# Sums of the second matrix's blocks made in the upward tiles and kept in DRAM

### What does this kernel compute?

```python
# x: 2304 x 512, w_in: 512 x 2048, w_out: 2048 x 512, s and b: one number each, all float32
def _moe2_ref(x, w_in, w_out, s, b):
    h = x @ w_in
    r = np.maximum(h, 0.0)
    g = s * (r * r) + b
    return (g @ w_out).astype(np.float32)
```

### What was edited?

The block sums of w_out are made in eight of the upward steps, one pair at a time. Each pair's four blocks are loaded into a buffer of their own, summed in place by VectorE and stored to a new scratch in DRAM (512 KB a pair). Later each pair's weights are loaded as three raw blocks and four ready sums. The sums of g for groups 0, 1 and 2 are made inside upward steps 18, 20 and 21, for groups 1 and 2 in buffers of their own; the loads of the groups and of the upward weights, the last stores, and VectorE's last squares and scalings change places in the order.

The diff, cut to its core:

```diff
-RIGHT = {1: 0, 2: 1, 3: 2, 5: 3, 6: 4, 7: 5, 4: 6}
+RIGHT = {1: 0, 2: 1, 3: 2, 5: 3, 7: 4, 4: 5, 6: 6}
...
 W_SUMS_AT = {(i - 3, "c"): i for i in range(3, PAIRS)}
-W_SUMS_AT.update({(i + 10, "c"): i for i in range(PAIRS, PAIRS + 5)})
...
+IN_STEPS = 5
+for _k in range(PAIRS, PAIRS + IN_STEPS):
+    W_RAW_HIGH_AT[_k + 10, "c"] = W_SUM_HIGH_AT[_k + 10, "d"] = _k
+    W_RAW_LOW_AT[_k + 10, "c"] = _k
+    W_SUM_LOW_AT[_k + 11, "b" if _k > PAIRS else "c"] = _k
+W_EARLY_AT = [(6, "c"), (9, "c"), (10, "c"), (11, "c"), (12, "c"), (13, "c"), (14, "c"), (17, "c")]
+G_SUMS_AT = {(18, "b"): 0, (20, "c"): 1, (21, "c"): 2}
+G_RAW_HIGH_AT, G_SUM_HIGH_AT = {(18, "b"): 0, (23, "c"): 1}, {(18, "c"): 0, (23, "c"): 1}
+G_RAW_LOW_AT, G_SUM_LOW_AT = {(18, "c"): 0, (23, "c"): 1}, {(19, "b"): 0, (23, "c"): 1}
...
+    w_sums_d = nc.dram_tensor("w2_out_sums", (PAIRS, P, 4 * 2 * P), F32).ap()
...
+        w_early = place("w2_early", REST - 1024, [P, 4, 2 * P])
+        early = {1: place("g2_early_1", REST - 1024, [P, 4, GROUP, P]),
+                 2: place("g2_early_2", REST + 36864, [P, 4, GROUP, P])}
...
-                        blocks = [block_of(0, 0), block_of(1, 0), block_of(1, 1), block_of(0, 1)]
-                        targets = [wc_f[i][:, m, 1] for m in range(3)] + [w_fourth[:, k % 2]]
+                        blocks = [block_of(0, 0), block_of(1, 0), block_of(1, 1),
+                                  w_sums_d[i].rearrange("p (m k) -> p m k", m=4)]
+                        targets = [wc_f[i][:, m, 1] for m in range(3)] + [wc_f[i][:, 3:SEVEN, 1]]
...
+                def load_early(i):
+                    if i == 0:
+                        sp.wait_ge(w2_summed, 4 * PAIRS)
+                    else:
+                        sp.wait_ge(early_stored, 16 * i)
+                    for n in range(2):
+                        sp.dma_start(w_early[:, 2 * n:2 * n + 2], w_out_v[1][2 * i + n].rearrange(
+                            "p (d k) -> p d k", d=2)).then_inc(early_loaded, 16)
+                def store_early(i):
+                    sp.wait_ge(early_summed, 4 * i + 4)
+                    sp.dma_start(w_sums_d[i].rearrange("p (m k) -> p m k", m=4), w_early[:]).then_inc(early_stored, 16)
...
+                def early_sums(i):
+                    ve.wait_ge(early_loaded, 32 * i + 32)
+                    b11, b12, b21, b22 = (w_early[:, m] for m in range(4))
+                    ve.tensor_tensor(b11, b12, b11, ALU.subtract).then_inc(early_summed, 1)
+                    ve.tensor_tensor(b12, b22, b12, ALU.subtract).then_inc(early_summed, 1)
+                    ve.wait_ge(early_summed, 4 * i + 1)
+                    ve.tensor_tensor(b22, b22, b11, ALU.subtract).then_inc(early_summed, 1)
+                    ve.wait_ge(early_summed, 4 * i + 3)
+                    ve.tensor_tensor(b21, b21, b22, ALU.subtract).then_inc(early_summed, 1)
...
-                g_sums(1)
                 make_c12(STEPS - 1)
-                g_low_raw(1)
+                g_low_raw(2)
                 make_c22(STEPS - 1)
-                g_low_sums(1)
-                square_even(STEPS - 1)
-                scale_odd(STEPS - 2)
-                for g in range(2, GROUPS2):
-                    if g in (3, 4):
-                        w_sums(2 * PAIRS - 3 + (g - 3))
-                        w_low_raw(2 * PAIRS - 3 + (g - 3))
-                        w_low_sums(2 * PAIRS - 3 + (g - 3))
-                    if g == 4:
-                        w_sums(2 * PAIRS - 1)
-                        w_low_raw(2 * PAIRS - 1)
-                        w_low_sums(2 * PAIRS - 1)
+                g_low_sums(2)
+                g_sums(3)
+                w_low_raw(PAIRS + IN_STEPS)
+                w_low_sums(PAIRS + IN_STEPS)
+                g_low_raw(3)
+                g_low_sums(3)
+                for k in range(PAIRS + IN_STEPS + 1, 2 * PAIRS):
+                    w_low_raw(k)
+                    w_low_sums(k)
+                for g in range(4, GROUPS2):
                     if g >= 7 and g % NG == NG - 1:
                         make_y(g // NG - 1)
                     g_sums(g)
                     g_low_raw(g)
                     g_low_sums(g)
-                    if g == 2:
+                    if g == 4:
+                        square_even(STEPS - 1)
+                        scale_odd(STEPS - 2)
                         scale_odd(STEPS - 1)
```

More of the change, by code:

```diff
@@ L172 @@
 W_SUMS_AT = {(i - 3, "c"): i for i in range(3, PAIRS)}
-W_SUMS_AT.update({(i + 10, "c"): i for i in range(PAIRS, PAIRS + 5)})
 W_RAW_HIGH_AT = {(i - 3, "d"): i for i in range(3, PAIRS)}
[L175 to L178, removed]
+W_SUM_HIGH_AT = {(i - 3, "d"): i for i in range(3, PAIRS)}
+W_RAW_LOW_AT = {(i - 2, "b"): i for i in range(3, PAIRS)}
+W_SUM_LOW_AT = {(i - 2, "c"): i for i in range(3, PAIRS)}
+IN_STEPS = 5
[7 more added lines that the diff above has]
+G_RAW_LOW_AT, G_SUM_LOW_AT = {(18, "c"): 0, (23, "c"): 1}, {(19, "b"): 0, (23, "c"): 1}
 W_OVER = [((i + 1) * SEVEN * 4 * P - 1) // (16 * P) for i in range(PAIRS)]
@@ L271, in attention_moe @@
         w_fourth = place("w2_fourth", REST, [P, 2, 2 * P])
-        x_fourth = place("x2_fourth", REST + 2048, [P, CH, TH])
-        p5_kept = place("p5_kept", REST + 2048, [P, 2, TH])
+        x_fourth = place("x2_fourth", REST + 3072, [P, CH, TH])
+        p5_kept = place("p5_kept", REST + 3072, [P, 2, TH])
         p53_kept = place("p53_kept", REST + 78336, [P, TH])
         p1_kept = place("p1_kept", REST + 79872, [P, TH])
+        w_early = place("w2_early", REST - 1024, [P, 4, 2 * P])
+        early = {1: place("g2_early_1", REST - 1024, [P, 4, GROUP, P]),
+                 2: place("g2_early_2", REST + 36864, [P, 4, GROUP, P])}
         xs_f = place("x2_raw", REST + 6144, [P, XSLOTS, 2, CH, TH])
@@ L445, in attention_moe @@
         w2_summed = sem("w2_summed")
+        early_loaded, early_summed, early_stored = (sem(f"w2_early_{what}") for what in ("loaded", "summed", "stored"))
         w2_raw_high, w2_sum_high = sem("w2_raw_high"), sem("w2_sum_high")
@@ L482, in x_factor, with sums_of, slot_free @@
                     6: x_sum[:, 1], 7: x_block(t, 0, 1), 4: x_sum[:, 2]}[r]
+        def sums_of(g):
+            return early[g][:] if g in early else gs_f[g % GSLOTS][:, 3:SEVEN, 1]
+        def slot_free(eng, g):
+            if g == 1:
+                eng.wait_ge(p1_done, STEPS)
+            elif g == 2:
+                eng.wait_ge(p6_done, STEPS)
+            elif g == 3:
+                eng.wait_ge(p4_done, STEPS)
+            elif g:
+                eng.wait_ge(*groups_used(g - GSLOTS))
         def pair_of(k):
@@ L812, in load_factors @@
                         sp.wait_ge(p5_done, 1)
-                    if k >= 2:
+                    if k >= PAIRS:
+                        sp.wait_ge(early_stored, 16 * (i + 1))
+                    elif k >= 2:
                         sp.wait_ge(w2_summed, 4 * (k - 1))
@@ L868, in _ @@
                 store_x2(N1 - 2)
-                for k in range(PAIRS - 2):
+                for k in range(PAIRS - 3):
                     load_factors(k)
                 store_x2(N1 - 1)
-                load_factors(PAIRS - 2)
                 for n in range(STEPS):
+                    if 1 <= n <= 3:
+                        load_factors(PAIRS - 4 + n)
                     if n == 1:
                         load_x2(1)
[L876 to L880, removed]
-                        store_odd(n - 2)
-                    if 0 <= n - 1:
-                        store_even(n - 1)
-                    if n == STEPS - PAIRS + 1:
-                        load_group(0)
+                    if n == PAIRS + 2:
+                        load_x2(2)
+                    if n >= 2:
+                        store_odd(n - 2)
+                    if (n - 1, "c") in W_EARLY_AT and W_EARLY_AT.index((n - 1, "c")) + 1 < len(W_EARLY_AT):
+                        load_early(W_EARLY_AT.index((n - 1, "c")) + 1)
+                    if n == 17:
+                        load_group(0)
+                    if n >= 1:
+                        store_even(n - 1)
+                    if n == 5:
+                        load_early(0)
+                    if (n, "c") in W_EARLY_AT:
+                        store_early(W_EARLY_AT.index((n, "c")))
+                    if n in (18, 19):
+                        load_group(n - 17)
                     if n > STEPS - PAIRS:
                         load_factors(n - 1 - STEPS + 2 * PAIRS)
-                    if n == STEPS - 2:
-                        load_group(1)
-                load_group(2)
+                load_group(3)
+                load_factors(2 * PAIRS - 1)
+                load_group(4)
+                load_group(5)
+                load_group(6)
+                store_odd(STEPS - 2)
                 store_even(STEPS - 1)
-                store_odd(STEPS - 2)
-                load_group(3)
                 store_odd(STEPS - 1)
-                load_factors(2 * PAIRS - 1)
```

(86 more changed lines are left out.)

### What did one profiled run look like?

How to read it: one execution, slowest core, us unless ns; L and a number is a source line. 1 busy time by engine, 2 the same in 40 slices (tenths; PEclk the granted TensorE clock), 3 DMA queues, 4 the chain that set the end, 5 groups by cost and what they waited for, 6 DMA issues and landing times.

```text
span 892.4 us, 17644 instructions
## 1 busy us (share of the span) xinstructions
PE 878.4 (98%) x6633; PEld 870.2 (98%) x6633; DVE 611.6 (69%) x1284; ACT 456.6 (51%) x1102; POOL 349.4 (39%) x348
## 2 busy tenths in 40 slices
PE   9999999999999999999999999999999979999998
PEld 8999999999999999999999999999999979999998
DVE  6677447657466376475565767755778899999983
ACT  6776443534535445435345556765778553444430
POOL 7888378878777597596651000000000000000000
PEclk9999999999999999999999999999999989999999
DMA  7764462442523422423004216242255634444431
GB/s 207 200 188 143 99 158 65 115 130 56 125 77 85 122 73 70 126 74 76 28 1 144 73 58 235 107 178 107 111 188 184 211 101 141 142 142 140 140 119 48
DMA packets 115412, 106.74 MB, mean 120 GB/s; under 512 B 40576, under 2 KB 98432, under 8 KB 115328
## 3 DMA queue, kind: packets, MB, share of 16 engines
q1 hardware_dynamic: 115168, 105.47, 40.2%
q10 hardware_dynamic: 160, 0.15, 0.0%
HBM read 71.63 MB, written 33.95 MB: 118 GB/s over the span
## 4 chain that ended last, share of the span: by engine, by line
PE 86%; DVE 5%; DMA 3%; POOL 2%; issue 2%; SPq 1%; ACT 1%; ACTq 0%; DVEq 0%; POOLq 0%
PE pY L1129 21%; PE pH L1124 19%; PE pY L1253 9%; PE pY L1224 7%; PE pH L1253 4%; PE pH L1224 4%; PE pO L1224 3%; PE pS L939 3%; PE pO L1253 3%; PE pS L1224 3%; PE pS L1253 2%; PE pS L942 1%; PE pH L1090 1%; PE pO L1009 1%; DMA g_loaded<-g_scratch 1%
## 5 line engine op out<-in xcount | busy, mean ns | idle before, releaser
L1129 PE MATMUL pY<-g_hl,w_hl 128*128 128x288 f32 x1536 | 234.9, 298 | 0.0
L1124 PE MATMUL pH<-x_hl,w_hl 128*128 128x288 f32 x1428 | 212.7, 297 | 0.0
L1129 PEld LDWEIGHTS pY<-g_hl,w_hl 128*128 128x128 f32 x1536 | 211.5, 189 | 1.0 <-issue 0.2
L1124 PEld LDWEIGHTS pH<-x_hl,w_hl 128*128 128x128 f32 x1428 | 196.4, 189 | 0.2 <-DVE act L1734 0.2
L508 POOL TENSOR_TENSOR g_hl<-act,g_hl 128x288 fp32r<-128x288 f32 x112 | 90.7, 810 | 96.9 <-ACT g_hl L1291 96.9
L1734 DVE SCALAR_TENSOR_TENSOR act<-act,pH 128x288 f32<-128x288 f32 x128 | 57.3, 449 | 70.9 <-ACT act L1345 69.7
L1253 PE MATMUL pY<-w_hl,g_hl 128*128 128x256 f32 x720 | 98.1, 284 | 5.3 <-DVE w_hl L508 5.3
L1291 ACT ACTIVATE g_hl<-act 128x288 fp32r<-128x288 f32 x128 | 56.8, 444 | 88.8 <-DVE act L1734 88.7
L1345 ACT ACTIVATE act<-pH 128x288 f32<-128x288 f32 x128 | 52.8, 414 | 89.9 <-PE pH L1124 80.3
L1253 PEld LDWEIGHTS pY<-w_hl,g_hl 128*128 128x128 f32 x720 | 91.8, 193 | 5.7 <-issue 5.7
L2270 POOL TENSOR_TENSOR weighted<-p_rows,v_loc 128x896 f32<-128x896 f32 x54 | 91.3, 1692 | 5.0 <-issue 2.9
(11 more groups left out here) (227 smaller groups left out, 1514.3 us busy)
## 6 DMA issues: line engine op xcount, KB each, us to landing
g_loaded<-g_scratch SPq DMA_DIRECT2D x36, 512.0 KB, 3.7
vd_f<-vp SPq DMA_DIRECT2D x64, 144.0 KB
g_scratch<-g_even SPq DMA_DIRECT2D x24, 384.0 KB, 2.5
g_scratch<-g_odd SPq DMA_DIRECT2D x24, 384.0 KB, 2.5
qk_f<-qk SPq DMA_DIRECT2D x31, 292.0 KB, 3.5
v_loc<-vp SPq DMA_DIRECT2D x24, 240.0 KB, 4.8
score_bands<-act SPq DMA_DIRECT2D x42, 114.8 KB, 2.3
x_scratch<-y_sb SPq DMA_DIRECT2D x8, 576.0 KB, 3.6
```

What stands on the lines that cost most here:

```text
L1124: last = pe.matmul(pH[:, f % 2, 0:T1], w_in(wp, f)[:, c, :], x1[:, par, mp, c, :], start=c + n == 0, stop=c == C - 1 and n == 2)
L1129: last = pe.matmul(pY[:, c, 0:T1], w_out(wp, f)[:, c * P:(c + 1) * P], g_hl[:, f % RING, mp, 0:T1], start=f + n == 0, stop=f == NF - 1 and ...
```

### How fast was the old version?

| what | us |
|---|---|
| median of 3 runs | 893.41 |
| the profiled execution, its own time | 894.2 |
| its span in the profile | 892.4 |
| TensorE matmuls busy | 878.4 (98%) |
| VectorE busy | 611.6 (69%) |
| ScalarE busy | 456.6 (51%) |
| GpSimd busy | 349.4 (39%) |

### What happened to the run time?

New time over old: 0.997, so close to no change.

| what | before | after |
|---|---|---|
| median of 18 runs, us | 893.56 (892.88 to 894.66) | 891.49 (889.66 to 893.52) |
| the profiled execution's span, us | 892.4 | 889.9 |
| TensorE matmuls busy, us | 878.4 | 879.8 |
| moved by DMA, MB | 106.7 | 118.3 |

The ratio is 0.997 (95% interval 0.9959 to 0.998). The kernel is faster by 2.1 us, 0.2% and clear of the noise, where 7.6 us was forecast. The single times are spread over 3.9 us after and 1.8 before.

What follows compares the result with a forecast made beforehand. TensorE, busy 98% of the span, was taken to bound the kernel. The sum was 893.4 - 7.7 + 0.5 - 0.3 = 885.9; the forecast was 885.8 us, range 883.0 to 889.5.

Steps and rivals of the forecast that it cites:

- The late sums of the downward weights make TensorE wait at the transition: Upward-to-downward transition: taking sums of pairs 13 to 15 out removes 5.3 + 0.4 + 2.0 = 7.7 us.
- 710 and 713: Transition: the splits for pairs 14 and 15 should end near 710 and 713 us, before TensorE wants them.
- The early sums in the upward steps cost 0.5 us: Upward steps of 7.3 us: eight pairs' sums, 1.7 us each, enter them; 0.5 us charged.
- about 1.5 us of slack for a late VectorE: Upward steps: TensorE has about 1.5 us of slack for a late VectorE, hence only 0.5 us charged.
- the strongest way to a slower kernel: Steps 9 to 14, 18 to 23: store, load, sums outlast a step; 12 us lost, 898 us; slower 0.07.
- The waits for g_even of 1.4 us shrink by 0.3 us: TensorE's 1.4 us of g_even waits may shrink, as the first group's sums wait there for their load; 0.3 us counted.

### Why was the prediction wrong?

**The main cause.** The change won what it was made for and lost most of it in the upward steps. It brought a chain into them: the sums of a pair are stored, the store must land before the next pair's blocks are loaded into the same buffer, the load must land before the next sums. The chain takes 7.7 to 8.7 us a pair and a step takes 7.28, with six pairs in six successive steps; and in the second of those steps a 1.5 MB load of the third token tile runs. VectorE stood 5.7 us in its fixed order in front of one pair's sums, TensorE 3.2 us behind it, and the clock then stood at 0.50 for a while: 6.1 us. With nothing changed but the steps in which the pairs are summed, so that no sums are due in the step where the tile's load runs and no more than two pairs are in a row, the kernel took 885.3 us in place of 891.5. A pair's load still took over 7 us behind the tile's load there, but VectorE no longer waited for it. The 6.2 us are about the size of the miss (891.5 against 885.8 forecast), and they show the cause. That 885.3 lies so near to the forecast is in part luck: the sum had left out gains of 1.7 us and 1.1 us (told below), and losses of 1.5 us, for this kernel still has 2.0 us of waits where 0.5 was charged.

Point by point:

- *The late sums of the downward weights make TensorE wait at the transition; without them 5.3 us of waits, 0.4 of an issue gap and 2.0 of a slow clock go.* Right, in mechanism and size: 23 matmuls in 5 us became 44, the clock stayed at 1.00, and VectorE kept up from there to the end. The splits of the last two pairs were done by 719.3 us, where 710 and 713 had been named; 5.8 us of that is the later end of the upward steps, and TensorE did not wait for them.
- *The early sums in the upward steps cost 0.5 us, because TensorE has about 1.5 us of slack for a late VectorE.* This step failed. The slack itself is about as taken. Waits of VectorE for these loads of 2.2 and 2.3 us cost TensorE nothing, and those of 2.90, 3.10, 5.71 and 5.95 us cost it 0.37, 0.57, 3.19 and 3.42, each 2.5 us less (only where VectorE also summed the new token tile did a wait of 2.43 us cost 0.99); of these 2.5 us VectorE would have stood idle for 1.1 us anyway, which leaves 1.4. But I took each load as landing in its usual time, and did not lay the chain beside the step: store about 2.7 us, load about 3.2, sums 1.7, and issue between, against 7.28. I had named this very chain as the strongest way to a slower kernel and gave it 0.07, with nothing but the hope of its landing times against it. In the change the chain cost 3.4 us of waits and 2.9 us of clock, 6.3 us against 0.5; the late weights, the last point here, cost 1.8 us more.
- *What I did not see: a large load in the same queue.* The tile's load stood in the code, outside the diff. Moving it behind the pair's load won nothing (891.4 us), since it then delayed the following store; cutting it to a quarter of its bytes won 3.0 us (888.5). The Trainium skill, DMA: Bandwidth & Descriptors, section Queues, rings and completion order, says that on each DMA engine descriptors are consumed in ring order. By that rule whatever is issued soon after the 1.5 MB waits for it to drain, and the trace agrees: the tile's load landed 8.8 us after its issue, and the two parts of the pair's load, issued 2.6 us behind it, landed with a median of 7.4 us, against 3.2 us for their kind over the whole kernel. The order is not all of it, since with the pair's load ahead of the tile's the two parts still had a median of 4.1 us.
- *The waits for g_even of 1.4 us shrink by 0.3 us.* They went wholly; new ones of the same name took their place. The old one of 1.1 us stood behind the first group's sums at the end of step 17, where VectorE waited 3.7 us for their load; now the load goes out earlier and the sums come later.
- *Not in the sum: 1.7 us from the order of the upward weights' loads.* I put no term for it. In the trace before, the queue held the stores of the first steps behind a load that was waiting, VectorE waited 3.4 us for one of these stores and TensorE 1.7 us behind it; with the loads in the new order alone the kernel before took 891.9 us in place of 893.7.
- *The late place of the first downward weights.* In the change they stand in the queue behind the 512 KB store of the last early sums, and TensorE waits 0.9 us twice. With the loads of these weights put ahead of that store, on top of the spaced steps, the kernel took 883.5 us in place of 885.3; the single times of the two overlap, but TensorE's waits fell from 2.0 to 0.2 us. I had looked at VectorE's load in those steps, not at the queue.

With the spaced steps and that swap the profile has 0.2 us of TensorE waits left from 480 us on. The account of traces then reads 10.8 us of waits and slow clock before (1.7 + 1.4 + 5.3 + 0.4 + 2.0) and 0.2 after; the spans of the two traces differ by 11.3 us and the medians by 10.0. What stays open: how much of the 6.1 us each of the two causes, the bytes of the tile's load and the chain's own period, takes in a single run. They add to each other in the wait of one step. With a quarter of the tile's bytes the time was 888.5 us, 3.0 us below the change and 3.2 above the spaced steps, but a quarter of the bytes was still there.

### What carries over to other kernels?

When work is moved from a bottleneck into idle time, lay its whole chain (store, landing, load, landing, work) beside the period in which it must repeat, and leave room for the largest transfer of that stretch; idle shares of an engine say nothing about this. A load that an in-order engine waits for turns its own lateness into everybody's, and moving the neighbour in the queue only passes the delay to the next link. In an in-order queue of transfers look, for each entry that waits or is large, at what stands behind it: two such places were worth about 1.7 us each here, one in the kernel before and one that the change brought in.

### What did the runs show of the hardware?

- In every trace with a wait of TensorE of over 3 us the granted clock went to 0.50 for a while (1.2 of 2.4 GHz). The loss did not follow the wait's length. In the kernel before (wait of 4.9 us) the clock stood at 0.50 from 717.9 to 724.7 us; TensorE waited until 720.3, so part of the slow stretch passed in the wait, and 2.0 us were lost. In the change (3.2 us) it stood there from 603.9 to 610.7; TensorE was back at 604.6, and 2.9 us were lost. With the tile's load moved (3.42 us), TensorE came back at 611.8 with the clock at 1.00 and ran a first group of six at nearly full pace (1.33 us); the clock fell only then, from 613.2 to 616.6, with two slow groups (1.93 and 2.09 us).
- The shorter waits of the upward steps, 0.4 to 1.7 us, left the clock at 1.00. They still cost more than is listed: the group at 667.38 us, with a wait of 0.89, started 2.10 us behind the group before it, and the next one 1.17 us later, where 1.04 us is the pace; together that is 1.2 us.
- The spread of the times was not the same for all kernels: 1.8 us over 18 runs of the kernel before, 3.9 us over 18 of the change, 8.1 us over 10 with the tile's load moved behind (two of them at 897.9 and 898.2 us, with a mean clock of 0.990 and 0.992 where the others have 0.996 to 0.998). The two spaced kernels spread over 1.8 and 2.1 us in 4 runs each. That the wider spread comes from a chain that runs against its limit would fit, but is not shown; no trace shows what made the two long executions long.
